# One attention and two MLP layers on one core: the second product of the first MLP's token tiles 1 and 2 formed by Strassen's seven products

## The edit

MLP 1, tile 0, keeps its second product. Meanwhile the seven combinations of a 256x256-blocked w_out that Strassen's scheme needs are made for each pair p of blocks f (VectorE adds, ScalarE rounds the high part, GpSimd subtracts for the low part), written to DRAM (`kept`, per pair 128 x 3584 floats), and for tiles 1 and 2 read back pair by pair. For those tiles the seven combinations of g are made on VectorE and ScalarE, and each pair's second product becomes seven products of 256x256x256, each six matmuls with 256 moving columns, into seven PSUM banks; that leaves one bank for the first product. After 8 pairs VectorE adds the seven sums up to x2. The leaky rectifier moves partly to ScalarE. MLP 2's w_out is split during tiles 1 and 2, 13 of its 16 blocks go through DRAM and come back in MLP 2. In MLP 2 the reciprocal is replaced by exp(-ln) on ScalarE and a Newton step on VectorE; the output rows are copied by VectorE. The attention's code stays, but for the first combinations that are made in its last units.

```diff
--- before.py
+++ after.py
...
 P = 128
-HIGH_BLOCKS = 6
+EARLY = 3
+AHEAD = 10
 LAG = 3
 WARM = 10
...
         den = banks[5]
-        g_ps = banks[4:6]
+        PRODUCTS = ((3, 0, 0), (2, 1, 6), (4, 2, 4), (0, 4, 5), (1, 3, 1), (5, 5, 2), (6, 6, 3))
+        m2_ps, m5_ps, m1_ps, m3_ps, m4_ps, m6_ps, m7_ps = (banks[b_] for _, _, b_ in PRODUCTS)
...
+            def store_wc(p):
+                if p > 0:
+                    sp.wait_ge(wc_stored, 16 * p)
+                sp.wait_ge(wc_lo_ready, 5 * p + 5)
+                sp.dma_start(kept[p], wc[p % 2][:, :, :, :].rearrange("p a s c -> p (a s c)").bitcast(F32)
+                             ).then_inc(wc_stored, 16)
+            def load_wc(i):
+                if i < 2:
+                    sp.wait_ge(wc_stored, 16 * (NP - 1 + i))
+                    sp.wait_ge(g0_free, NF - 2)
+                    if i == 1:
+                        sp.wait_ge(tile0_done, KC)
+                else:
+                    sp.wait_ge(m_done, 7 * (i - 1))
+                sp.dma_start(wc[i % 2][:, :, :, :].rearrange("p a s c -> p (a s c)").bitcast(F32), kept[i % NP]
+                             ).then_inc(wc_loaded[i % 2], 16)
...
+            def bounce(j):
+                sp.wait_ge(split_done, NF + j + 1)
+                sp.dma_start(kept_w2[j], w_out[:, j % EARLY, :, :].rearrange("p a c -> p (a c)").bitcast(F32)
+                             ).then_inc(bounced[j % EARLY], 16)
...
+            def w_raw_hi(p):
+                act.wait_ge(wo_loaded, 32 * p + 32)
+                if p > 1:
+                    act.wait_ge(g0_free, 2 * p - 2)
+                    act.wait_ge(wc_stored, 16 * (p - 1))
+                nc.scalar.activation(wc[p % 2][:, 0, 0:2, :], raw_w[:, 0:4:3, :], ACT.Copy
+                                     ).then_inc(wc_hi_ready, 1)
+                nc.scalar.activation(wx[p % 2][:, 0, :, :], raw_w[:, 1:3, :], ACT.Copy
+                                     ).then_inc(wc_hi_ready, 1)
+            def w_sums_hi(p):
+                for i, (first, last, at) in enumerate(((0, 2, 2), (2, 3, 4), (3, 5, 5))):
+                    act.wait_ge(wsum_made, 3 * p + i + 1)
+                    nc.scalar.activation(wc[p % 2][:, 0, at:at + last - first, :], wsum[:, first:last, :],
+                                         ACT.Copy).then_inc(wc_hi_ready, 1)
...
+            def rectify(n):
+                act.wait_ge(h1_done, n + 1)
+                if n >= 2:
+                    act.wait_ge(g1_made, n - 1)
+                if n >= NF + 4:
+                    act.wait_ge(gc_lo_ready, 4 * ((n - NF) // 2 - 1))
+                elif n >= 4:
+                    act.wait_ge(g0_lo_ready, n - 3)
+                ps, q_ = l1_bank(n)[:, :], 2 * (n % 2)
+                nc.scalar.activation(below[:, n % 2, :], ps, ACT.Relu, scale=-1.0)
+                nc.scalar.activation(gbuf[:, n // 2 % 2, q_:q_ + 2, :].rearrange("p h c -> p (h c)"), ps, ACT.Relu
...
+            def split_hi_part(s):
+                act.wait_ge(split_loaded[s % 2], 16 * (s // 2) + 16)
+                j = s - NF
+                if s >= FIRST2:
...
+            def gc_hi(p):
+                before = 7 * (p - 1)
+                if p > 0:
+                    act.wait_ge(m_done, before + 2)
+                act.wait_ge(g1_made, NF + 2 * p + 2)
+                nc.scalar.activation(gc[:, 0, 0:2, :], gbuf[:, p % 2, 0:4:3, :], ACT.Copy
+                                     ).then_inc(gc_hi_ready, 1)
+                for i, (first, last, used) in enumerate(((0, 1, 3), (1, 3, 5), (3, 5, 7))):
+                    if p == 0 and i == 2:
+                        for m in range(KC):
+                            x2_hi0(m)
+                        act.wait_ge(g0_free, NF - 1)
+                    act.wait_ge(gsum_made, 3 * p + i + 1)
+                    if p > 0:
+                        act.wait_ge(m_done, before + used)
+                    nc.scalar.activation(gc[:, 0, 2 + first:2 + last, :], gsum[:, first:last, :], ACT.Copy
+                                         ).then_inc(gc_hi_ready, 1)
...
+            def h_parts(n, f, x2_block=None):
...
-                nc.scalar.activation(babs[:, :], babs[:, :], ACT.Identity, bias=one_eps[:, 0:1]
-                                     ).then_inc(hw_ready, 1)
...
                 nc.scalar.activation(num[:, f % 2, :], ps, ACT.Identity, scale=a_sb[:, 1:2],
                                      bias=a_sb[:, 0:1]).then_inc(h_read, 1)
-            def store_rows(t):
-                act.wait_ge(rows_free, t + 1)
-                act.wait_ge(g_free, 2 + STEPS1 + NF * t + NF)
-                for m in range(MB):
-                    nc.scalar.activation(staged[:, m, :], acc_ps[m][:, :], ACT.Copy
-                                         ).then_inc(acc_free, 1)
+                act.wait_ge(q_made, n + 1)
+                nc.scalar.activation(guess[:, :], staged[:, 1, :] if first else den[:, :], ACT.Ln, bias=one_eps[:, 0:1]
+                                     ).then_inc(logged, 1)
+                act.wait_ge(logged, n + 1)
+                nc.scalar.activation(guess[:, :], guess[:, :], ACT.Exp, scale=-1.0
+                                     ).then_inc(guessed, 1)
+                if first:
+                    start_sums(TILES - 1, 2, 4)
+                if x2_block is not None:
+                    x2_hi(TILES - 1, x2_block)
...
+            def w_sums(p):
+                dve.wait_ge(wo_loaded, 32 * p + 32)
+                if p > 0:
+                    dve.wait_ge(wc_lo_ready, 5 * p)
+                nc.vector.tensor_tensor(wsum[:, 0:2, :], raw_w[:, 0:2, :], raw_w[:, 2:4, :], ALU.add
+                                        ).then_inc(wsum_made, 1)
+                nc.vector.tensor_tensor(wsum[:, 2, :], raw_w[:, 0, :], raw_w[:, 3, :], ALU.add
+                                        ).then_inc(wsum_made, 1)
+                nc.vector.tensor_tensor(wsum[:, 3:5, :], raw_w[:, 1:4:2, :], raw_w[:, 0:4:2, :], ALU.subtract
+                                        ).then_inc(wsum_made, 1)
...
+            def leaky(n):
+                q_ = 2 * (n % 2)
+                half = gbuf[:, n // 2 % 2, q_:q_ + 2, :].rearrange("p h c -> p (h c)")
+                dve.wait_ge(h1_read, n + 1)
+                nc.vector.scalar_tensor_tensor(out=half, in0=below[:, n % 2, :],
+                                               scalar=alpha_sb[:, n % NF:n % NF + 1], in1=half,
+                                               op0=ALU.mult, op1=ALU.add).then_inc(g1_made, 1)
+            def g_sum_one(p):
+                dve.wait_ge(g1_made, NF + 2 * p + 2)
+                nc.vector.tensor_tensor(gsum[:, 0, :], gbuf[:, p % 2, 0, :], gbuf[:, p % 2, 3, :], ALU.add
+                                        ).then_inc(gsum_made, 1)
...
+            def gc_lo(p, i):
+                first, last = ((0, 2), (2, 3), (3, 5), (5, 7))[i]
...
+                if i > 0:
+                    dve.wait_ge(gsum_made, 3 * p + i)
+                nc.vector.tensor_tensor(gc[:, 1, first:last, :], src, gc[:, 0, first:last, :].bitcast(F32),
+                                        ALU.subtract).then_inc(gc_lo_ready, 1)
...
+            def combine(t, first, last):
+                one_one, one_two = x2_part(t, 0, 0), x2_part(t, 0, 1)
+                two_one, two_two = x2_part(t, 1, 0), x2_part(t, 1, 1)
+                done = 7 * NP * (t - 1) + 7 * (NP - 1)
+                parts = ((one_two, m5_ps, ALU.add, 4, 1, 0),
+                         (one_one, m5_ps, ALU.subtract, 4, 2, 0),
+                         (two_two, m2_ps, ALU.subtract, 4, 4, 0),
...
+                    dst, ps, op, products, copies, earlier = parts[i]
+                    dve.wait_ge(m_done, done + products)
+                    dve.wait_ge(copied, 4 * (t - 1) + copies)
+                    if earlier:
+                        dve.wait_ge(combined, 8 * (t - 1) + earlier)
+                    nc.vector.tensor_tensor(dst, dst, mb(ps), op).then_inc(combined, 1)
...
+            def newton(d, r, done):
+                nc.vector.scalar_tensor_tensor(out=d, in0=d, scalar=1.0 + 1e-6, in1=r, op0=ALU.add,
+                                               op1=ALU.mult).then_inc(residue, 1)
+                dve.wait_ge(residue, done)
+                nc.vector.scalar_tensor_tensor(out=d, in0=d, scalar=2.0, in1=r, op0=ALU.subtract,
+                                               op1=ALU.mult).then_inc(dve_t, 1)
...
-                                               ).then_inc(q_made, 1)
-                dve.wait_ge(q_made, m + 1)
-                nc.vector.reciprocal(den[:, :], den[:, :]).then_inc(dve_t, 1)
...
+                dve.wait_ge(guessed, m + 1)
+                newton(d, guess[:, :], m + 1)
+                dve.wait_ge(dve_t, m + 1)
...
+            def split(s):
+                src, dst = staged[:, 2 + s % 2, :], w_in[:, s]
+                pool.wait_ge(split_loaded[s % 2], 16 * (s // 2) + 16)
```

(297 more changed lines are left out.)

358 lines of the change are left out of this document (191 added, 167 removed).

## The computation

```python
# attention, per step t:  state = gamma*state + k v^T ;  y = scale * q state
h = x @ w_in                                   # MLP 1: 1536x512 @ 512x2048
g = np.maximum(h, 0.0) + alpha * np.minimum(h, 0.0)
x = g @ w_out                                  # 1536x2048 @ 2048x512
h = x @ w_in2                                  # MLP 2, same shapes
P = a[0] + a[1]*h + a[2]*h**2 + a[3]*h**3
Q = 1.0 + abs(b[0])*abs(h) + abs(b[1])*h**2
out = (P / (Q + 1e-6)) @ w_out2
```

## The kernel as it stood

| | |
|---|---|
| median of 3 runs | 588.5 us (588.5 to 588.57) |
| the profiled execution | 588.79 us, its traced span 587.1 us |
| TensorE matmul (PE) busy | 579.0 us, 99% |
| VectorE (DVE) busy | 382.4 us, 65% |
| GpSimd (POOL) busy | 328.3 us, 56% |
| ScalarE (ACT) busy | 250.5 us, 43% |
| HBM read, written | 26.24 MB, 3.15 MB |
| granted TensorE clock | 1.0 in all stretches |

### Profiler output for the unedited kernel

How to read it: one execution, slowest core, us unless ns; L and a number is a source line. 1 busy time by engine, 2 the same in 40 slices (tenths; PEclk the granted TensorE clock), 3 DMA queues, 4 the chain that set the end, 5 groups by cost and what they waited for, 6 DMA issues and landing times.

```text
span 587.1 us, 8827 instructions
## 1 busy us (share of the span) xinstructions
PE 579.0 (99%) x3047; PEld 483.4 (82%) x3047; DVE 382.4 (65%) x373; ACT 250.5 (43%) x419; POOL 328.3 (56%) x281
## 2 busy tenths in 40 slices
PE   7999999999999999999999999999999999999997
PEld 6898888888888888888888888888888888888886
DVE  5776533434543343543443999989899888898985
ACT  3554111011211011201103777776776676777664
POOL 0042999950000000088887789987767767767673
PEclk9999999999999999999999999999999999999999
DMA  9996333330000000023332000000100000100001
GB/s 184 224 231 158 103 97 107 107 89 1 0 0 0 0 0 0 1 75 104 92 104 89 20 18 1 0 2 1 72 0 0 0 0 0 73 0 2 2 0 71
DMA packets 63482, 29.73 MB, mean 51 GB/s; under 512 B 41312, under 2 KB 57952, under 8 KB 63456
## 3 DMA queue, kind: packets, MB, share of 16 engines
q1 hardware_dynamic: 50832, 26.24, 17.2%
q10 hardware_dynamic: 12624, 3.15, 2.7%
HBM read 26.24 MB, written 3.15 MB: 50 GB/s over the span
## 4 chain that ended last, share of the span: by engine, by line
PE 98%; DMA 1%; ACT 0%; DVE 0%; issue 0%; SPq 0%; DVEq 0%
PE bank L795 44%; PE bank L745 15%; PE bank L748 15%; PE bank L749 15%; PE bank L728 2%; PE bank L694 2%; PE bank L683 2%; PE bank L720 2%; DMA raw_q<-in_q 1%; PE bank L708 1%; PE bank L814 1%; DVE x_lo L448 0%; DVE qs L425 0%; ACT x_hi L290 0%; ACT kT L286 0%
## 5 line engine op out<-in xcount | busy, mean ns | idle before, releaser
L537 DVE RECIPROCAL bank<-bank 128x512 f32<-128x512 f32 x47 | 158.2, 3366 | 1.6
L619 POOL TENSOR_TENSOR w_low<-staged,zero 128x512 f32 x40 | 41.7, 1042 | 171.9 <-PE bank L795 127.2
L331 ACT ACTIVATE g_hi<-bank 128x512 fp32r<-128x512 f32 x48 | 28.8, 599 | 218.7 <-PE bank L795 215.6
L745 PE MATMUL bank<-x_hi,w_low 128*128 (+1 forms) x240 | 93.7, 390 | 0.3 <-DVE x_lo L448 0.3
L749 PE MATMUL bank<-x_hi,w_low 128*128 (+1 forms) x240 | 93.4, 389 | 0.0
L748 PE MATMUL bank<-x_lo,w_low 128*128 (+1 forms) x240 | 93.4, 389 | 0.0
L486 DVE TENSOR_TENSOR g_lo<-bank,g_hi 128x512 fp32r<-128x512 f32 x48 | 33.2, 692 | 89.2 <-ACT g_hi L331 89.2
L654 POOL TENSOR_TENSOR g_lo<-g,g_hi 128x512 fp32r<-128x512 f32 x47 | 60.8, 1293 | 35.4 <-ACT g_hi L331 35.4
L795 PE MATMUL bank<-g_hi,w_low 128*128 128x512 f32 x240 | 78.7, 389 | 0.0
L642 POOL TENSOR_TENSOR upper<-upper,hsq 128x512 f32<-128x512 f32 x48 | 62.2, 1295 | 29.5 <-ACT upper L363 29.2
L795 PE MATMUL bank<-w_low,g_hi 128*128 128x512 f32 x240 | 73.8, 389 | 0.0
(11 more groups left out here) (82 smaller groups left out, 1016.4 us busy)
## 6 DMA issues: line engine op xcount, KB each, us to landing
staged<-in_moe_w_in SPq DMA_DIRECT2D x32, 256.0 KB, 2.6
staged<-in_moe_w_out SPq DMA_DIRECT2D x32, 256.0 KB, 2.6
raw_k<-in_k ACTq DMA_DIRECT2D x12, 256.0 KB, 4.6
raw_q<-in_q SPq DMA_DIRECT2D x12, 256.0 KB, 5.7
vt<-in_v SPq DMA_DIRECT2D x12, 256.0 KB, 5.9
out<-staged SPq DMA_DIRECT2D x11, 256.0 KB, 2.1
out<-staged SPq DMA_DIRECT2D x2, 128.0 KB, 2.0
token_decay<-in_decay SPq DMA_DIRECT2D x1, 8.0 KB, 1.7
```

The costliest lines, as they stand in the source:

```text
L537: nc.vector.reciprocal(den[:, :], den[:, :]).then_inc(dve_t, 1)
L619: pool.tensor_tensor(hi, src, zero[:, :].unsqueeze(1).to_broadcast([P, 1, HB]), ALU.add).then_inc(w_hi_made, 1)
L745: mm = nc.tensor.matmul(ps, hi, xh, start=kc == 0, stop=False)
```

## Forecast, written ahead of the run

TensorE, busy 99% of the span, was taken to bound the kernel where the change acts. 588.5 - 9.8 + 3 + 2 = 583.7 us, between 577 and 594; faster 0.68, same 0.09, slower 0.23.

## Measured

Run time went up by 1.7%.

The changed kernel takes 598.59 us (median of 4 runs, 597.39 to 600.0) against 588.5 us: the ratio is 1.0172, 95% interval 1.0142 to 1.0202. That is slower by 1.7%, and outside the forecast range. The four executions lie in two pairs, near 597.4 and 599.9 us, with a mean granted clock of 0.994 to 0.997 and 0.991; the trace is of the longer kind (599.77 us).

What follows compares the result with a forecast made beforehand.

Steps and rivals of the forecast that it cites:

- the price of the start of tile 0: MLP 1, tile 0: GpSimd's eight splits and first pair's low parts delay the second product, an estimated 3 us back.
- The gain of the seven products: MLP 1, tiles 1 and 2: 672 256-column matmuls at 0.115 us take 77.3 us, not 87.0; TensorE sheds 9.8 us.
- The seams: Where MLP 2 starts: VectorE's combining adds and ScalarE's copies hold banks TensorE needs, an estimated 2 us back.
- the new quotient of ln, exp and a Newton step: MLP 2 loop: VectorE and ScalarE instructions take at most 5.3 us against TensorE's 5.44 us a block, so it just fits.
- The strongest way to a slower time: Combination reads plus w_out traffic at a 231 GB/s ceiling: about seven pairs take 14.7 us, kernel about 614 us; held unlikely.

## Review

### Why the prediction was wrong

**The main cause.** The forecast was 583.7 us, a gain of 4.8; the kernel lost 10.1. The step that failed is the price of the start of tile 0, the token tile that keeps its old product while the combinations are made. It was put at 3 us, for GpSimd's queue alone, and the slowing of VectorE and GpSimd by one another at nothing; the stretch up to the end of that tile's products came out 13.0 us longer. VectorE's new steps in that tile take two SBUF inputs while GpSimd works from SBUF too, and each slows the other: 1468 and 1449 ns in place of some 750 and 690. Together with GpSimd's queue, which had eight splits ahead of the first pair's low parts, that let TensorE stand for 8.1 us in four waits, and about 4 us more went in matmuls at half clock behind them. With the rectified values of that tile in PSUM and GpSimd's first low parts made earlier (their rows loaded to match), and nothing else changed, the kernel takes 586.53 us instead of 598.59: 12.1 of the 13.0 us are gone. PSUM alone gives 6.9 us, the order alone 3.7. With the values in PSUM the order is worth another 5.2 us (591.73 to 586.53), so GpSimd's queue too cost more than the 3 us set for it. Even with both the gain is 2.1 us and not 4.8.

**How the price could have been seen.** The forecast took the length of each VectorE and GpSimd instruction from the kernel before. There every VectorE instruction of MLP 1 and 2 but one reads or writes a PSUM bank, as the names of its operands in the groups by line show (g_lo<-bank,g_hi; g<-num,bank). Apart from the reciprocal (3.37 us), those of 512 columns take 0.68 to 0.76 us, also while GpSimd works. The one with two SBUF inputs (g_lo<-g,g_hi, 256 columns, at the run's end) ran with GpSimd idle. The diff has instructions whose operands are all SBUF tiles (below, gbuf, g0, wsum), for which no row of before gave a price beside a busy GpSimd. The Trainium skill, "SBUF — State Buffer", section "Who interferes with whom", states the rule: a VectorE instruction with two SBUF inputs contends with a GpSimd instruction that reads SBUF, and one with at most one SBUF input, outside the modes that use both ports, does not. This case agrees: 1468 ns with two such inputs, 753 ns with one of them moved to PSUM, 751 ns with two of them while GpSimd rests.

**The gain of the seven products.** Said was that 256-column matmuls run at an estimated 0.115 us, so that 9.8 us go. They run at 0.120 us and 6.4 us go. The mechanism was right, but a third of the term did not come: the estimate rested on three weight loads at the end of the run. The starts of the narrow matmuls beside them, 0.12 us apart (582.12 to 582.36 us for two), were the nearer price. With all second products of MLP 1 cut into 256-column halves in the kernel before, and nothing else, that kernel took 8.3 us more, at the same 0.120 us a matmul, so this is no effect of the new DMA traffic. At that pace 7 products for 8 give 7%, not 12.5%, of the 87 us.

**The seams.** Two microseconds were set for the start of MLP 2, where the banks change hands; the two waits there are 0.61 and 0.49 us, 1.6 us with the slow starts behind them. The change from tile 1 to tile 2 was not counted; TensorE waits 1.62 us there, and 0.53 us in the kernel with both edits.

**MLP 2.** Said was that the new quotient of ln, exp and a Newton step just fits TensorE's 5.44 us a block. It does: from its first second product to the end the traces have 254.0 us before and after.

**DMA.** The strongest way to a slower time was named as DMA at a ceiling of 231 GB/s. It did not come: the slices reach 338 GB/s, and TensorE has no wait for a combination. The kernel became slower by another way, and by less than the 614 us of that rival.

### What to carry to other kernels

A change that saves work on the bounding engine is priced by whether its new helpers keep up in the stage where they are made, and that stage can be one whose own matmuls are untouched. When a step moves from PSUM operands to SBUF operands beside a busy GpSimd, its old length no longer holds: look at both operands before a row's duration is carried over. Price a narrower matmul by its measured pace, and remember that a wait of TensorE can cost more than its length: behind two waits here another 4 us went at half clock.

### What the runs showed of the hardware

The slowing is mutual: between 60 and 166 us GpSimd's subtraction for the split of w_in took 1502 ns on average in the changed kernel and 1359 ns once VectorE's values lay in PSUM. The granted clock of TensorE fell to half behind a wait of 2.49 us and within one of 3.50 us in the changed kernel, and stayed full behind one of 2.85 us with GpSimd's order alone changed; what decides it, these runs do not show. At half clock 12 matmuls took 5.25 instead of 2.72 us. Two matmuls of 256 columns, each with its weight load, cost 0.24 us against 0.227 us for one of 512.
